# Windowed attention with one exponential block a head: own keys and the tile in front added together

## The chip, the cores and the metric

The kernel runs on one core of a Trainium2 chip. The metric is the time of the whole program on the device in microseconds, the median of several runs.

## The reference

Three stages, one behind the other, for 4 batches of 768 tokens (3072 rows in all):

```
# attention, 8 heads of 64, window 128, 4 sink keys
scores = q @ k.T / sqrt(64)
keep   = (pos_k < 4) | ((pos_q - pos_k >= 0) & (pos_q - pos_k < 128))
a      = exp(where(keep, scores, -1e9) - max); a = a / (sum(a) + 1e-9)
x      = a @ v                                     # 3072 x 512
# SoLU block
h      = x @ w_in                                  # 3072 x 1024
solu   = h * exp(h - max) / (sum + 1e-9)
x2     = ((solu - mean) / sqrt(var + 1e-6) * g_ln) @ w_out
# one expert of eight for each token
e, g   = argmax and its softmax weight of x2 @ w_gate
out    = g * (relu(x2 @ w1[e]) @ w2[e])
```

All is float32.

## The kernel before

The rows are cut into 24 tiles of 128 tokens, six for each batch. Attention, the SoLU block and the routing run as one pipeline over the tiles (0 to about 510 us); the experts follow, expert by expert. Iteration t of the pipeline works on three tiles: attention of tile t + 1 (called `a`), the first product m1 and the layer norm of tile t, and the second product m2 of tile t - 1; the row of tile t - 2 is ranked and sent to its expert by an indirect DMA. Iteration -1 has attention alone; iteration 0 has no m2 and also prepares w_out and the gate's weights (`scale_out`, `out_high`, `out_low`, `wprime`). The last iteration with attention is t = 22.

Each engine has its own `iteration` function, an order written out by hand, and semaphores tie them. Each engine takes its instructions in that order; a wait holds all that stands behind it on that engine.

Window attention of a tile has two key tiles: its own and the one in front, with 4 sink columns between, so a head's block `prob` is 128 x 260: columns 0 to 127 for the tile in front, 128 to 131 sinks, 132 to 259 own. The heads go in four pairs p. For each pair: TensorE `qk` (the float32 product is made of a high and a low part of K, `KH` and `KL`), VectorE `mask_scores` (adds the mask, scales, takes the row's maximum), ScalarE `exps` (exponential and row sum), VectorE `invert`, GpSimd `normalise` (times the reciprocal), TensorE `flip` (two transposes a head into the PSUM bank `PT`, which holds one pair), ScalarE `move_pt` (copies the bank to `pts`). Then TensorE `pv` multiplies the transposed blocks with V of the tile in front, `vt[1 - par]`, and V of the tile, `vt[par]`, into `OT`:

```
pe.matmul(dst, vt[1 - par][:, h * D:h * D + D], pts[:, p, 2 * j * P:2 * j * P + P],
          start=(p == 0), stop=False, skip_group_check=True)
op = pe.matmul(dst, vt[par][:, h * D:h * D + D], pts[:, p, (2 * j + 1) * P:(2 * j + 2) * P],
               start=False, stop=False, skip_group_check=True)
```

TensorE's order in an iteration is: m1 first half, qk of pair 1, m1 to three quarters, flip 0, qk 2, rest of m1, rank, flip 1, qk 3, m2 0 to 18, flip 2, m2 18 to 36, flip 3, m2 36 to 48, the sinks' transpose, pv, transposes of the first half of the normalised block (`flip_solu`, L1312), the sinks' product, transposes of the second half, qk of pair 0 of the next tile.

The layer norm's chain: VectorE maxima (L888) of HB, ScalarE exp (L651), VectorE product (L906), in `solu` also `invert` of pair 3, statistics (L912, L914), sums (L919), GpSimd `norm_solu`: two operations on one column (L467, L469) and two scalings of 512 columns of `ubuf` (L473). After that GpSimd sends the row (L480) and makes K's low part for a later tile (L444). ScalarE copies the transposed block to `LTh` (L659) and VectorE takes the low part `LTl` (L923). VectorE's `split_q_low` (L974) makes the low part of Q of tile t + 2, which the last qk of the iteration needs. Next to the first tile VectorE also makes the low parts of w_in (`in_low`, L985).

SyncE loads; `load_v(a)` waits until pv of tile a - 1 is done.

## Time and profile before

| | |
|---|---|
| time, median of 3 runs | 897.43 us (896.6 to 900.86) |
| the profiled execution's own time | 898.7 us |
| its span, first to last instruction | 897.0 us |
| TensorE busy | 833.3 us, 93% |
| VectorE busy | 450.4 us, 50% |
| ScalarE busy | 436.7 us, 49% |
| GpSimd busy | 423.8 us, 47% |
| mean granted TensorE clock | 0.980 |

The span is that of one profiled execution. Shares of busy time are means over stages with different limits. PE is TensorE's matmul queue, DVE VectorE, ACT ScalarE, POOL GpSimd, SPq SyncE's DMA queue. TensorE's instructions are pipelined: the length of a record is longer than the distance to the next. In a timeline, `[0.15 <-DVE LTl L923]` says how long the engine had been idle and what released it. A row with x4 is four such instructions merged.

### The profile page before, as it was taken

The page shows a single profiled execution, that of the slowest core. Times are in us where ns is not written, and L with a number is a line of the kernel's source. Part 1 is how long each engine was busy: PE and PEld are TensorE (multiplying, and loading weights), DVE is VectorE, ACT ScalarE, POOL GpSimd, SP SyncE. Part 2 cuts the span into 40 slices and gives each one's busy share as a digit, 9 for nine tenths or more (in the row PEclk, how much of TensorE's full clock was granted, in tenths as well). Part 3 has the DMA queues.
Part 4 walks back from the last instruction along what each step waited for, and adds up shares of the span by engine and source line. Part 5 has one row for each costly group of instructions (what it writes and reads, how often), then busy time and mean ns, then how long its engine had stood idle before and what let it go on. Part 6 is the DMA issues. An engine that isn't in the chain of part 4 may idle for free.

```text
span 897.0 us, 17128 instructions
## 1 busy us (share of the span) xinstructions
PE 833.3 (93%) x5349; PEld 710.5 (79%) x5350; DVE 450.4 (50%) x1545; ACT 436.7 (49%) x1031; POOL 423.8 (47%) x538
## 2 busy tenths in 40 slices
PE   3999999999999999999997399999999999996995
PEld 2579888999888998889986278888888888874884
DVE  4876677776777766767756631321312314133120
ACT  5665666765666656667554042422423324243221
POOL 4875655566555566555644515061150610638400
PEclk9999999999999999999998699999999999998998
DMA  9742343333443223341016354161251612545110
GB/s 274 208 107 61 95 106 96 73 73 73 109 102 86 72 73 97 97 102 49 25 36 200 132 208 140 48 212 47 100 162 44 210 59 66 191 138 185 47 38 21
DMA packets 39022, 95.63 MB, mean 107 GB/s; under 512 B 5677, under 2 KB 7725, under 8 KB 38960
## 3 DMA queue, kind: packets, MB, share of 16 engines
q1 hardware_dynamic: 30624, 74.62, 29.8%
q0 software_dynamic: 4160, 12.61, 3.6%
q10 hardware_dynamic: 4176, 7.63, 3.2%
q8 instruction: 31, 0.51, 0.3%
q14 instruction: 31, 0.25, 0.1%
HBM read 80.14 MB, written 15.76 MB: 107 GB/s over the span
## 4 chain that ended last, share of the span: by engine, by line
PE 81%; DVE 5%; ACT 4%; POOL 3%; issue 3%; DMA 2%; SPq 1%; ACTq 0%; POOLq 0%; DVEq 0%
PE HB L1425 16%; PE XB L1297 15%; PE HB L1271 14%; PE bank L1446 12%; PE bank L1450 6%; PE bank L1235 3%; PE bank L1435 3%; PE bank L1220 2%; PE bank L1237 2%; PE bank L1221 2%; DVE LTl L923 2%; PE bank L1210 2%; PE bank L1211 2%; PE HB L1312 2%; ACT LTh L659 2%
## 5 line engine op out<-in xcount | busy, mean ns | idle before, releaser
L450 POOL TENSOR_SCALAR prob<-prob,rinv 128x260 f32<-128x260 f32 x192 | 90.8, 484 | 174.3 <-DVE rinv L872 174.3
L1181 DVE TENSOR_TENSOR hTl<-bank,hTh 128x512 fp32r<-128x512 f32 x56 | 38.8, 692 | 184.0 <-ACT hTh L819 180.2
L609 ACT ACTIVATE prob<-prob,nmax 128x260 f32<-128x260 f32 x192 | 96.8, 508 | 43.6 <-DVE nmax L855 41.8
L566 POOL DMA_INDIRECT out<-yr,ids x28 | 28.8, 1029 | 165.4 <-issue 165.4
L814 ACT ACTIVATE hbuf<-HB 128x512 f32<-128x512 f32 x56 | 33.4, 597 | 123.5 <-PE HB L1425 123.5
L542 POOL TENSOR_TENSOR WL<-est,WH 128x1024 fp32r<-128x1024 f32 x32 | 77.4, 2418 | 2.7
L540 POOL TENSOR_SCALAR WH<-est 128x1024 fp32r<-128x1024 f32 x32 | 34.8, 1086 | 89.9 <-DMA est<-w 89.8
L855 DVE CUSTOM_DVE_ANT_0 prob<-bank,mask 128x260 f32<-128x260 f32 x192 | 74.7, 425 | 4.2 <-PE bank L1211 3.0
L617 ACT COPY pts<-bank 128x512 f32<-128x512 f32 x96 | 55.8, 581 | 41.5 <-PE bank L1221 41.2
L923 DVE TENSOR_TENSOR LTl<-HB,LTh 128x512 fp32r<-128x512 f32 x48 | 33.1, 690 | 84.1 <-ACT LTh L659 84.0
L1446 PE MATMUL bank<-WH,hTh 128*128 128x512 f32 x224 | 64.5, 410 | 8.6 <-POOL WL L542 8.6
L832 ACT ACTIVATE yr<-bank,gates 128x512 f32 x28 | 19.3, 688 | 105.8 <-PE bank L1450 105.8
L1210 PE MATMUL bank<-KH,qs 128*128 128x260 f32 x192 | 57.9, 322 | 11.0 <-POOL mask L401 10.8
L1425 PE MATMUL HB<-WH,x2h 128*128 128x512 f32 x224 | 62.4, 401 | 4.8 <-DVE x2l L1167 2.6
L444 POOL TENSOR_TENSOR KL<-kraw,KH 128x1056 fp32r<-128x1056 f32 x24 | 60.2, 2507 | 5.0 <-ACT KH L596 4.4
L1425 PE MATMUL HB<-WL,x2h 128*128 128x512 f32 x224 | 62.2, 400 | 0.0
L1446 PE MATMUL bank<-WL,hTh 128*128 128x512 f32 x224 | 61.8, 398 | 0.0
L1425 PE MATMUL HB<-WH,x2l 128*128 128x512 f32 x224 | 61.6, 397 | 0.0
L1297 PE MATMUL XB<-WOL,LTh 128*128 128x260 f32 x384 | 60.3, 291 | 0.0
L1297 PE MATMUL XB<-WOH,LTl 128*128 128x260 f32 x384 | 60.1, 290 | 0.0
L1271 PE MATMUL HB<-WIH,xTh 128*128 128x512 f32 x192 | 53.9, 402 | 4.3 <-DVE LTl L923 4.1
L1450 PE MATMUL bank<-WH,hTl 128*128 128x512 f32 x224 | 56.8, 396 | 0.0
(170 smaller groups left out, 2098.8 us busy)
## 6 DMA issues: line engine op xcount, KB each, us to landing
est<-w SPq DMA_DIRECT2D x64, 512.0 KB, 4.4
kraw<-kT SPq DMA_DIRECT2D x48, 264.0 KB, 4.3
qraw<-qT SPq DMA_DIRECT2D x48, 256.0 KB, 5.2
xs<-routed ACTq DMA_DIRECT2D x29, 257.0 KB, 2.7
vt<-v SPq DMA_DIRECT2D x24, 256.0 KB, 3.1
routed<-padrow SPq DMA_DIRECT2D x8, 257.0 KB, 3.2
wst<-w_in SPq DMA_DIRECT2D x4, 512.0 KB, 7.1
wso<-w_out SPq DMA_DIRECT2D x4, 512.0 KB, 6.9
```

The lines of the kernel that those rows point to most:

```text
L444: pool.tensor_tensor(KL[:, :, cols], kraw[par][:, :, :], KH[:, :, cols], ALU.subtract).then_inc(k_low, 1)
L450: pool.tensor_scalar(prob[:, h, :], prob[:, h, :], rinv[:, h:h + 1], 1.0, ALU.mult, ALU.mult).then_inc(normed, 1)
L542: pool.tensor_tensor(WL[par][:, c, :], est[c % STAGE][:, :], WH[par][:, c, :], ALU.subtract).then_inc(ew_lowp, 1)
L609: act.activation(prob[:, h, :], prob[:, h, :], ACT.Exp, bias=nmax[:, h:h + 1], scale=-1.0, accum_out=esum[:, h, 0:1]).then_inc(exped, 1)
L617: act.copy(pts[:, p, :], PT[:, :]).then_inc(pt_out, 1)
L855: dve.tensor_tensor_reduce(out=prob[:, h, :], in0=S[h % 2][:, 0:WIN], in1=mask[:, min(i, NMASK - 1), :], scale=-SCALE, scalar=3e38, op0=AL ...
L1210: pe.matmul(S[h % 2][:, 0:WIN], qs[par][:, h, :], KH[:, h, window_of(i)], start=True, stop=False)
L1271: op = pe.matmul(HB[:, n * DM:n * DM + DM], x[:, P * c:P * c + P], w[:, c, n * DM:n * DM + DM], start=(k, c) == ("hh", 0), stop=(k, c) == ...
L1297: op = pe.matmul(XB[:, n, 0:XH], x[:, P * c:P * c + P], w[:, c, n * XH:n * XH + XH], start=(k, c) == ("hh", 0), stop=(k, c) == ("lh", FC - 1))
L1425: op = pe.matmul(HB[:, n * DM:n * DM + DM], x[:, P * c:P * c + P], w[par][:, c, n * DM:n * DM + DM], start=(k, c) == ("hh", 0), stop=(k, c ...
L1446: pe.matmul(OT[:, :], hTh[:, P * f:P * f + P], w[:, DC + f // 2, (f % 2) * DM:(f % 2) * DM + DM], start=(j == 0 and k == "hh" and c == 0), ...
L1450: op = pe.matmul(OT[:, :], hTl[:, P * f:P * f + P], WH[par][:, DC + f // 2, (f % 2) * DM:(f % 2) * DM + DM], start=False, stop=(f == FC - 1))
```

## The change

A key of the own tile is kept at or below the diagonal, one of the tile in front above it, so the two halves of a head's block never overlap. GpSimd's `normalise` now adds the half of the tile in front into the own half (both heads of a pair in one instruction) once the exponentials are there, and then scales sinks and own half alone (132 columns). `flip` transposes this one block: one transpose a head, four heads into the PSUM bank, so that there are two flips a tile with four transposes each, two copies `move_pt`, and a new `keep_prev` on VectorE behind each, which multiplies the bank by a 0/1 mask `below` and so writes the part of the tile in front beside the copy. The product becomes (both parts) x V + (part in front) x (V in front - V): `v_differ` on GpSimd subtracts V from V of the tile in front, in place, at the start of each tile; it waits for V's load. The number of value products stays. The masks for the sink columns of the first two tiles are made in another way, at the start.

The order changes too: flip 0 (heads 0 to 3) stands where flip 1 stood, flip 1 (heads 4 to 7) where flip 3 stood. ScalarE copies behind the exponentials of pair 2, and behind `split_q_high`. VectorE's first `keep_prev` stands in `solu` ahead of the statistics, the second behind `weigh`, and `split_q_low` now waits until GpSimd has normalised the block; `scale_out(3)` stands behind it. The diff (semaphores' declarations and the sinks' masks left out):

```diff
--- before.py
+++ after.py
@@ -91,6 +91,7 @@
         vsraw = sb(one, "vsraw", [P, H * D], F32)
         vs = sb(one, "vs", [P, H * D], F32R)
         mask = sb(one, "mask", [P, NMASK, WIN], BF16)
+        below = sb(one, "below", [P, P], BF16)
         attn_end = nc.sbuf_base
         WIH = sb(one, "WIH", [P, DC, F], F32R)
         WIL = sb(one, "WIL", [P, DC, F], F32R)
@@ -408,15 +413,23 @@
...
+            def make_below():
+
+                pool.memset(below[:, :], 1.0).then_inc(below_made, 1)
+                pool.wait_ge(below_made, 1)
+                pool.affine_select(out=below[:, :], in_=below[:, :], compare_op=ALU.is_gt, fill=0.0,
+                                   base=0, pattern=[[-1, P]], channel_multiplier=1).then_inc(below_made, 1)
 
             def make_routing():
 
@@ -445,9 +458,22 @@
 
             def normalise(a, p):
 
+                pool.wait_ge(exped, H * a + 2 * p + 2)
+                both = slice(2 * p, 2 * p + 2)
+                pool.tensor_tensor(prob[:, both, P + NS:WIN], prob[:, both, P + NS:WIN], prob[:, both, 0:P], ALU.add).then_inc(merged, 1)
+                pool.wait_ge(merged, HP * a + p + 1)
                 pool.wait_ge(inverse, HP * a + p + 1)
                 for h in (2 * p, 2 * p + 1):
-                    pool.tensor_scalar(prob[:, h, :], prob[:, h, :], rinv[:, h:h + 1], 1.0, ALU.mult, ALU.mult).then_inc(normed, 1)
+                    pool.tensor_scalar(prob[:, h, P:WIN], prob[:, h, P:WIN], rinv[:, h:h + 1], 1.0, ALU.mult, ALU.mult).then_inc(normed, 1)
+
+            def v_differ(a, par):
+
+                pool.wait_ge(v_in[par], 16 * (a // 2 + 1))
+                if a == 0:
+                    pool.wait_ge(dve_const, 5)
+                else:
+                    pool.wait_ge(weighted, HP * a)
+                pool.tensor_tensor(vt[1 - par][:, :], vt[1 - par][:, :], vt[par][:, :], ALU.subtract).then_inc(v_step, 1)
 
             def copy_sinks(a):
 
@@ -491,6 +517,7 @@
                 first = t == -1
                 second = t == 0
                 if att:
+                    v_differ(t + 1, 1 - par)
                     normalise(t + 1, 0)
                     if first:
                         normalise(t + 1, 1)
@@ -522,6 +549,7 @@
             make_mask(1)
             split_low(0, 0, 0)
             make_mask(2)
+            make_below()
             iteration(-1, 1, 1, True, False, False)
             make_routing()
             iteration(0, 0, 2, True, True, False)
@@ -610,11 +638,11 @@
                                    accum_out=esum[:, h, 0:1]).then_inc(exped, 1)
 
             def move_pt(a, p):
-                act.wait_ge(transposed, HP * a + p + 1)
+                act.wait_ge(transposed, 2 * a + p + 1)
 
                 if a > 0:
-                    act.wait_ge(weighted, HP * (a - 1) + p + 1)
-                act.copy(pts[:, p, :], PT[:, :]).then_inc(pt_out, 1)
+                    act.wait_ge(weighted, HP * (a - 1) + 2 * p + 2)
+                act.copy(pts[:, 2 * p, :], PT[:, :]).then_inc(pt_out, 1)
 
             def move_sinks(a):
                 act.wait_ge(sink_T, a + 1)
@@ -711,15 +739,14 @@
                 if row and moe:
                     gate(t - 2)
                 if att:
+                    exps(t + 1, 2)
                     move_pt(t + 1, 0)
-                    exps(t + 1, 2)
                     if i == 1:
                         sink_high(t + 1)
                     if first:
                         split_k_high(t + 2, par, i)
                     if second:
                         out_high(1)
-                    move_pt(t + 1, 1)
                 if last:
                     expert_high(0, 0, range(0, 2))
                 if moe:
@@ -730,19 +757,15 @@
                     gate(t - 1)
                 if att:
                     exps(t + 1, 3)
-                    if first:
-                        move_pt(t + 1, 2)
                     if i is not None:
                         split_q_high(t + 2, par)
                     if t == 1:
 
                         act.wait_ge(w_prime, 1)
                         split_k_high(t + 3, 1 - par, ahead)
-                    if not first:
-                        move_pt(t + 1, 2)
+                    move_pt(t + 1, 1)
                     if second:
                         out_high(2)
-                    move_pt(t + 1, 3)
                     move_sinks(t + 1)
                     if second:
                         out_high(3)
@@ -850,7 +873,7 @@
                     dve.wait_ge(scores, H * a + h + 1)
                     if h == 2 * p and a > 0:
 
-                        dve.wait_ge(transposed, HP * (a - 1) + p + 1)
+                        dve.wait_ge(transposed, 2 * (a - 1) + p // 2 + 1)
                         dve.wait_ge(sink_copied, SINK_STEPS * a)
                     dve.tensor_tensor_reduce(out=prob[:, h, :], in0=S[h % 2][:, 0:WIN],
                                              in1=mask[:, min(i, NMASK - 1), :],
@@ -870,6 +893,15 @@
                 if a > 0:
                     dve.wait_ge(normed, H * (a - 1) + 2 * p + 2)
                 dve.reciprocal(rinv[:, cols], rden[:, cols]).then_inc(inverse, 1)
+
+            def keep_prev(a, p):
+
+                if a == 0:
+                    dve.wait_ge(below_made, 2)
+                dve.wait_ge(pt_out, 2 * a + p + 1)
+                heads = lambda x: x.rearrange("k (h q) -> k h q", h=4)
+                dve.tensor_tensor(heads(pts[:, 2 * p + 1, :]), heads(PT[:, :]),
+                                  below[:, None, :].to_broadcast([P, 4, P]), ALU.mult).then_inc(pt_prev, 1)
 
             def invert(a, p):
                 guard(a, p)
@@ -908,6 +940,7 @@
                 dve.reduce_sum(lnst[:, 16:17], lnst[:, 20:23], AX.X).then_inc(ln_step, 1)
                 if with_invert:
                     invert(t + 1, 3)
+                    keep_prev(t + 1, 0)
                 dve.wait_ge(ln_step, at + 1)
                 dve.bn_stats(lnst[:, 2:8], ubuf[:, 0:DM])
                 dve.wait_ge(ln_step, at + 3)
@@ -1062,8 +1095,11 @@
                     solu(t, att)
                 elif att:
                     invert(t + 1, 3)
+                    keep_prev(t + 1, 0)
                 if row and moe:
                     weigh(t - 2, par)
+                if att:
+                    keep_prev(t + 1, 1)
                 if last:
                     expert_low(0, 0, range(2, DC))
                     choose(t - 1)
@@ -1071,6 +1107,9 @@
                 if second:
                     scale_out(2)
                 if att and i is not None:
+                    if moe:
+
+                        dve.wait_ge(lnp_step, LNP_STEPS * t + 4)
                     split_q_low(t + 2, par)
                 if second:
                     scale_out(3)
@@ -1212,29 +1251,29 @@
 
             def flip(a, p):
 
-                if HP * a + p > 0:
-                    pe.wait_ge(pt_out, HP * a + p)
-                for j in range(2):
-                    h = 2 * p + j
+                if 2 * a + p > 0:
+                    pe.wait_ge(pt_prev, 2 * a + p)
+                for j in range(4):
+                    h = 4 * p + j
                     pe.wait_ge(normed, H * a + h + 1)
-                    pe.transpose(PT[:, 2 * j * P:2 * j * P + P], prob[:, h, 0:P], ident[:, :])
-                    op = pe.transpose(PT[:, (2 * j + 1) * P:(2 * j + 2) * P], prob[:, h, P + NS:WIN], ident[:, :])
+                    op = pe.transpose(PT[:, j * P:j * P + P], prob[:, h, P + NS:WIN], ident[:, :])
                 op.then_inc(transposed, 1)
 
             def pv(a, p, par):
 
-                pe.wait_ge(pt_out, HP * a + p + 1)
+                pe.wait_ge(pt_prev, 2 * a + p // 2 + 1)
                 if p == 0:
-                    pe.wait_ge(v_in[par], 16 * (a // 2 + 1))
+                    pe.wait_ge(v_step, a + 1)
                     if a > 0:
 
                         pe.wait_ge(xT_low, a)
                 for j in range(2):
                     h = 2 * p + j
                     dst = OT[D * j:D * j + D, P * p:P * p + P]
-                    pe.matmul(dst, vt[1 - par][:, h * D:h * D + D], pts[:, p, 2 * j * P:2 * j * P + P],
+                    cols = slice((h % 4) * P, (h % 4) * P + P)
+                    pe.matmul(dst, vt[1 - par][:, h * D:h * D + D], pts[:, 2 * (p // 2) + 1, cols],
                               start=(p == 0), stop=False, skip_group_check=True)
-                    op = pe.matmul(dst, vt[par][:, h * D:h * D + D], pts[:, p, (2 * j + 1) * P:(2 * j + 2) * P],
+                    op = pe.matmul(dst, vt[par][:, h * D:h * D + D], pts[:, 2 * (p // 2), cols],
                                    start=False, stop=False, skip_group_check=True)
                 op.then_inc(weighted, 1)
 
@@ -1345,7 +1384,6 @@
                 if moe:
                     m1(t, 12, 18)
                 if att:
-                    flip(a, 0)
                     qk(a, 2, par, i)
                 if moe:
                     m1(t, 18, 24)
@@ -1354,20 +1392,15 @@
                 if second:
                     wprime(0)
                 if att:
-                    flip(a, 1)
+                    flip(a, 0)
                     qk(a, 3, par, i)
                 if second:
                     wprime(1)
-                if x2:
-                    m2(t - 1, 0, 18)
-                if att:
-                    flip(a, 2)
-                if second:
                     wprime(2)
                 if x2:
-                    m2(t - 1, 18, 36)
-                if att:
-                    flip(a, 3)
+                    m2(t - 1, 0, 36)
+                if att:
+                    flip(a, 1)
                 if second:
                     wprime(3)
                 if x2:
```

## Rows read from the trace of the kernel before

**Rows 1.** Chain that ended last, share of the span by engine

```profile
PE 81%; DVE 5%; ACT 4%; POOL 3%; issue 3%; DMA 2%; SPq 1%; ACTq 0%; POOLq 0%; DVEq 0%
```

**Rows 2.** TensorE by stretch: from:to, length, busy (matmuls), clock, DMA share, GB/s

```profile
29.15:52.80 23.65, 22.21 (x134) 1.00 0.60 156
...
73.10:471.40 398.30, 394.54 (x3167) 1.00 0.32 80
...
262.89:281.84 18.95, 18.80 (x152) 1.00 0.33 77
```

**Rows 3.** Timeline of TensorE, two transposes of one flip: start, length

```profile
275.66 0.27 PE L1220 MATMUL bank<-ident,prob 128*128 128x128 f32 x1
275.77 0.27 PE L1221 MATMUL bank<-ident,prob 128*128 128x128 f32 x1
```

**Rows 4.** Timeline, the turn from one tile to the next

```profile
279.69 0.66 PE L1312 MATMUL HB<-ident,ubuf 128*128 128x128 f32 x4
...
280.39 0.58 ACT L659 CAST LTh<-HB 128x512 fp32r<-128x512 f32 x1 [2.27 <-PE HB L1312]
...
281.00 0.69 DVE L923 TENSOR_TENSOR LTl<-HB,LTh 128x512 fp32r<-128x512 f32 x1 [3.73 <-ACT LTh L659]
...
281.84 1.16 PE L1271 MATMUL HB<-WIH,xTh 128*128 128x512 f32 x4 [0.15 <-DVE LTl L923]
```

**Rows 5.** Timeline of VectorE, ScalarE and GpSimd in the tile 262.89 to 281.84

```profile
267.51 0.49 ACT L609 ACTIVATE prob<-prob,nmax 128x260 f32<-128x260 f32 x1
...
270.10 0.69 DVE L888 TENSOR_REDUCE lnst<-HB 128x1 f32<-128x512 f32 x1 [0.84 <-PE HB L1271]
270.64 0.59 ACT L617 COPY pts<-bank 128x512 f32<-128x512 f32 x1 [0.60 <-PE bank L1221]
...
274.00 0.67 DVE L912 BATCH_NORM_STATS2 lnst<-ubuf 128x6 f32<-128x512 f32 x1
...
275.79 0.57 POOL L467 TENSOR_TENSOR pw<-lnst,half 128x1 f32<-128x1 f32 x1
...
276.06 1.22 DVE L974 TENSOR_TENSOR qs<-qraw,qs 64x1024 fp32r<-64x1024 f32 x1
...
276.46 0.95 POOL L469 TENSOR_SCALAR pw<-lnst,pw 128x1 f32<-128x1 f32 x1
277.52 1.51 POOL L473 TENSOR_SCALAR ubuf<-ubuf,pw 128x512 f32<-128x512 f32 x2
...
279.20 1.12 POOL L480 DMA_INDIRECT routed<-xrow,posu  x1 [0.17 <-issue]
...
280.35 2.47 POOL L444 TENSOR_TENSOR KL<-kraw,KH 128x1056 fp32r<-128x1056 f32 x1
```

**Rows 6.** Timeline of GpSimd, the last tile that has attention work

```profile
466.02 0.26 POOL L469 TENSOR_SCALAR pw<-lnst,pw 128x1 f32<-128x1 f32 x1
```

**Rows 7.** Costliest groups: shapes, count, busy us, mean ns, idle before

```profile
L450 POOL TENSOR_SCALAR prob<-prob,rinv 128x260 f32<-128x260 f32 x192 | 90.8, 484 | 174.3 <-DVE rinv L872 174.3
```

**Rows 8.** DMA issues: count, KB each, median us to landing

```profile
vt<-v SPq DMA_DIRECT2D x24, 256.0 KB, 3.1
```

**Rows 9.** Timeline of VectorE: W_in's low halves in t = -1, a batch's sink subtraction

```profile
25.53 5.08 DVE L985 TENSOR_TENSOR WIL<-wst,WIH 128x1024 fp32r<-128x1024 f32 x3 [0.67 <-ACT WIH L678]
...
253.45 0.68 DVE L980 TENSOR_TENSOR vs<-vsraw,vs 32x512 fp32r<-32x512 f32 x1
```

**Rows 10.** Timeline, end of iteration t = 0 and start of t = 1

```profile
46.55 1.23 POOL L461 TENSOR_TENSOR sinkp<-prob,sinkp 128x32 f32<-128x32 f32 x1
...
48.57 0.89 DVE L992 TENSOR_SCALAR wso<-wso,gcol 128x512 f32<-128x512 f32 x2 [0.91 <-DMA wso<-w_out]
...
48.78 1.91 POOL L473 TENSOR_SCALAR ubuf<-ubuf,pw 128x512 f32<-128x512 f32 x2
...
49.50 1.05 ACT L683 CAST WOH<-wso 128x1024 fp32r<-128x1024 f32 x1 [0.52 <-DVE wso L992]
...
52.70 1.16 PE L1271 MATMUL HB<-WIH,xTh 128*128 128x512 f32 x4 [0.16 <-DVE LTl L923]
```

More of the change, by code:

```diff
@@ L184, in pipeline_kernel @@
         normed = sem("normed")
+        merged = sem("merged")
+        below_made = sem("below_made")
         transposed = sem("transposed")
         pt_out = sem("pt_out")
+        pt_prev = sem("pt_prev")
+        v_step = sem("v_step")
         weighted = sem("weighted")
@@ L409, in make_mask @@
                 pool.wait_ge(pool_const, n + 3)
-                if i == 0:
-                    pool.memset(own[:, 0:n_sink] if n_sink else sinks, 0.0 if n_sink else MASKED).then_inc(pool_const, 1)
-                elif i == 1:
-                    pool.memset(prev[:, 0:n_sink] if n_sink else sinks, 0.0 if n_sink else MASKED).then_inc(pool_const, 1)
-                else:
-                    pool.memset(sinks, 0.0 if n_sink else MASKED).then_inc(pool_const, 1)
-                if i <= 1:
-                    pool.wait_ge(pool_const, n + 4)
-                    pool.memset(sinks, MASKED).then_inc(pool_const, 1)
+                if i <= 1:
+                    pool.memset(sinks, MASKED).then_inc(pool_const, 1)
+                    pool.wait_ge(pool_const, n + 4)
+                    window_sinks = (own, prev)[i][:, 0:max(n_sink, 1)]
+                    pool.tensor_scalar(sinks[:, 0:max(n_sink, 1)], window_sinks, 0.0, MASKED,
+                                       ALU.is_equal if n_sink else ALU.is_le, ALU.mult).then_inc(pool_const, 1)
+                else:
+                    rest = sinks[:, n_sink:NS] if n_sink < NS else sinks
+                    pool.memset(rest, MASKED if n_sink < NS else 0.0).then_inc(pool_const, 1)
+            def make_below():
[3 more added lines that the diff above has]
+                                   base=0, pattern=[[-1, P]], channel_multiplier=1).then_inc(below_made, 1)
             def make_routing():
```

## The prediction

> **What bounds the kernel now.** I began with the chain of waits that ended last: TensorE holds 81% of it, in the expert part as well as in the pipelined part [rows 1]. Then I cut the span into stretches by the start of the first-layer products (m1) of successive tiles. From 73.10 to 471.40 there are 21 tiles in 398.3 us, 18.97 us each, and TensorE is busy for 394.5 of them; one such tile, 262.89 to 281.84, has 18.80 of 18.95 us busy [rows 2]. The iteration t = 0, 29.15 to 52.80, is different: 23.65 us for less TensorE work, 22.21 busy [rows 2]. So in 21 tiles work taken off TensorE's queue is worth its own time, as long as no other chain becomes late, and in the first two or three iterations it is worth nothing, and what ends there last has to be read by itself.
>
> In the steady tile two chains run close beside TensorE. The first is the turn of the tile: the transposes of the first half of the normalised block at 279.69, the ScalarE copy at 280.39, the VectorE subtraction (LTl) at 281.00, and m1 of the next tile at 281.84 [rows 4]. The second is the layer norm: the maximum of m1's second half (270.10), exp, product, statistics (274.00), GpSimd's small operations (275.79, 276.46), and its two scalings of ubuf, 277.52 to 279.03 [rows 5]. The first of these ends at about 278.28, and the transposes that need it start at 279.69 [rows 4, 5]: 1.4 us of slack. It is TensorE's own queue that sets the tile.
>
> **What is removed.** Sixteen transposes a tile become eight. Successive transposes start 0.11 us apart (275.66, 275.77) [rows 3]; a record's 0.27 us is its length in the pipeline, not its cost. 8 x 0.11 = 0.88 us a tile. Of this one flip (0.44) falls in front of m1's end and two flips less one behind it (0.44). ScalarE loses two copies of 0.59 [rows 5], which nothing waits for.
>
> **What is added on GpSimd.** No row shows a two-head addition. A subtraction of 1056 columns takes 2.47 us [rows 5], 2.34 ns a column; 256 columns are 0.60 by that, and with a start-up of some 0.15 I take 0.74 (bounds 0.6 and 0.9). v_differ is 512 columns: 1.2 to 1.3. Normalising a head takes 0.484 at 260 columns [rows 7] and a 512-column scaling takes 0.755 (1.51 for two) [rows 5]: 1.1 ns a column, so 132 columns are 0.34. A pair of heads is then 0.74 + 0.68 = 1.42 instead of 0.94. But the addition needs only the exponentials and can run while VectorE makes the reciprocals, which the old normalise waited for.
> At the tile's start GpSimd ends the K subtraction at 282.82 [rows 5], 1 us into the tile; at the new pace 1.5 us in. V is issued when the values have been weighted and lands in 3.1 us (median) [rows 8], about 1 us in, so v_differ runs from 1.5 to 2.8, the first pair is done near 4.2, and the second, whose exponentials come at 5.2 (268.0 and the read of the sum behind it) [rows 5], near 6.7. m1 used to end 7.0 in (the maximum behind it starts 7.2 in [rows 5]); now 0.44 earlier, so that the first flip wants heads 0 to 3 between 6.64 and 6.97. No stall; if V landed 2 us later there would be one of 0.3.
>
> **What is added on VectorE.** keep_prev reads 512 columns of PSUM and one SBUF tensor, as the LTl subtraction does: 0.69 each [rows 4], twice a tile. The first sits in the layer norm chain, in front of the statistics. That chain starts 0.44 earlier (m1 ends 0.44 earlier, and the copy of the first flip takes the place of the copy at 270.64 [rows 5]), so the statistics begin at 274.00 - 0.44 + 0.69 = 274.25. The first copy and its mask are done there, and the second flip, at 275.66 - 0.88 = 274.78, may overwrite the bank: 0.4 us to spare.
> The second keep_prev: flip ends 275.2, copy to about 276.05, VectorE free at 276.5, done 277.2; the last two pairs of the value products want it near 277.7. Hidden by 0.5 us.
>
> **The moved subtraction of Q.** split_q_low (276.06, 1.22 us) now waits for GpSimd's normalisation. In the old tile the GpSimd operation on one column beside it takes 0.95 us (276.46) [rows 5]; in the last attention tile, where there is no Q to split, the same operation takes 0.26 (466.02) [rows 6]. So it was held until the subtraction ended, and 0.69 us comes back in the very chain that keep_prev lengthens by 0.69. The scalings end at 279.03 - 0.44 + 0.69 - 0.69 = 278.6. Then VectorE splits Q from 278.65 to 279.87. Waiting behind it are the LTl subtraction, whose input is ready at 280.1 (281.00 - 0.88), and TensorE's first score product, at about 280.1. Slack 0.1 to 0.25 us: just hidden. So m1 of the next tile starts at 281.84 - 0.88, and the tile takes 18.07.
> In the three tiles of this stretch that open a batch VectorE also has the sink subtraction, 0.68 [rows 9], in front of the product. It makes the second flip wait some 0.4 and puts split_q_low past the LTl subtraction's time; there I count 0.47 gained.
> Steady part: 18 x 0.88 + 3 x 0.47 = 17.3 us.
>
> The new position of split_q_low also puts it beside the indirect DMA of the rows (279.20, starting 0.17 after the scalings end) [rows 5]. No row of before shows the two together. The Trainium skill (SBUF — State Buffer, Who interferes with whom) says that the port pair of VectorE and GpSimd is held for a whole instruction by whoever starts first, and that a VectorE instruction with two SBUF inputs takes it against GpSimd reads; held that way round it would make the rival below, and held by VectorE it costs nothing. The sum takes nothing for it: a semaphore wakes VectorE in some 0.05 us, ahead of GpSimd's 0.17.
>
> **The first iterations lose.** In t = -1 VectorE must now pass both keep_prev before it splits Q and W_in. The second is done near 24.3, the K subtraction of GpSimd (2.47 us, starting near 22.8) holds split_q_low until 25.3, and then it and four W_in subtractions of 1.2 each (as split_q_low in [rows 5]) run to 31.5, where they ended at 30.6 (25.53 + 5.08) [rows 9]. So x_low and the masks behind it are about 1 us later, and so is iteration 0, which hangs on them through ScalarE and GpSimd. In iteration 0 GpSimd is the late one: three pairs of heads at +0.48 on its path give 1.4, and the sink subtraction, 1.23 long beside split_q_low (46.55) [rows 10] and some 0.25 free of it, gives 1.0 back. The normalisation ends at 50.69 (48.78 + 1.91) + 1.0 + 1.4 - 1.0 = 52.1.
> Behind it now stand, one after another, split_q_low (1.22), scale_out(3) (0.89), ScalarE's out_high(3) (1.05) [rows 10], and only then ScalarE's copy of the transposed block, since it is behind out_high(3) in its queue: 55.3. The old ones ran at 48.57 and 49.50, beside the normalisation. From that copy to m1 it is 1.45 us (280.39 to 281.84) [rows 4]: m1 of t = 1 at 56.75 instead of 52.70 [rows 10], 4.0 us late. GpSimd's out_low(2) could slip in between split_q_low and scale_out(3) and hold the latter 2.4 us more; two scale_out instructions back to back kept GpSimd out (1.91 us for scalings that take 1.51) [rows 5, 10], so I take 4.25, bounds 1 and 6.5. In t = 1 GpSimd, late with out_low(2) and (3) and v_differ, holds the first flip by about what is saved: 0.
>
> **Sum.** -17.3 + 4.25 = -13.0 us. The profiled execution took 898.7 (span 897.0), which gives 885.7; from the median, 897.4, it is 884.4. I say 885.5. The part behind the attention moves as a whole.
>
> **Rivals.**
> A, the start costs little (1 us instead of 4.25: out_high(3) is not what ends last): 882. For it: iteration 0 has many chains and I have followed one. Against: the order of ScalarE's queue is fixed. 0.15.
> B, the turn of the tile binds. The slack behind split_q_low is 0.1 to 0.25 us; if the layer norm chain comes out 0.5 later than worked out (a keep_prev of 0.9, a slower wake-up, GpSimd late with the heads), half the gain goes: 21 x 0.45 - 4.25 = 5: 892.5. For it: it lies so close. Against: each duration has a near row. 0.2.
> C, slower: GpSimd's indirect DMA takes the port before VectorE. split_q_low then starts after it, at 278.6 + 0.17 + 1.12 = 279.9, ends at 281.1; the score products wait for it, LTl ends at 281.8 and m1 starts at 281.95. The tile takes 19.0 to 19.1, as long as before or 0.1 more; with the start's 4.25 the kernel takes 903. It decides as soon as the DMA starts before VectorE wakes. The skill's rule above would make this outcome if GpSimd started first. 0.07.
> D, V lands late at GpSimd (over 5 us) in many tiles or additions take 0.9: stalls of 0.2 at the first flip, 889.5. 0.08.
> The forecast, 881 to 890, has 0.5.
>
> **Range and chances.** 0.5% is 4.5 us, about what a measurement of this kernel can tell from no change. Forecast, A, D and over half of B lie beyond it: 0.83 faster, 0.1 the same, 0.07 slower. The range 879 to 893.5 leaves out C and the ends of B and of A. Bounds: -18.5 with a start of 1 and a gain also in t = 1; -5 with B.
>
> **What would show it.** TensorE: eight transposes a tile 0.11 apart and a tile of 18.07 us. GpSimd's one-column scaling 0.26 instead of 0.95. split_q_low ending 0.1 or more ahead of LTl's subtraction, no wait of TensorE for the Q split. keep_prev 0.69. m1 of t = 1 starting near 56.7, out_high(3) right behind scale_out(3). Wrong would be: TensorE waiting for Q's or the block's low half in each tile (B, C), split_q_low of 2 us beside the indirect DMA (C), or iteration 0 ending near 53 (A).

## The result: 0.4% faster, a quarter of the gain forecast

| | before | after |
|---|---|---|
| time, median (22 runs each) | 898.28 us (896.06 to 900.86) | 894.95 us (892.09 to 898.78) |
| ratio, 95% interval | | 0.9963 [0.9951, 0.9975] |
| profiled execution, own time and span | 898.7, 897.0 | 895.98, 894.3 |
| mean granted TensorE clock | 0.980 | 0.973 |

The change saves 3.3 us, less than the 4.5 us that I had set as the bound of "faster"; 885.5 us was forecast, in a range of 879 to 893.5. The page of after, engines and chain:

```profile
PE 824.0 (92%) x5157; PEld 694.3 (78%) x5158; DVE 493.1 (55%) x1593; ACT 413.4 (46%) x983; POOL 507.3 (57%) x660
```

```profile
PE 80%; DVE 5%; issue 4%; POOL 4%; ACT 3%; DMA 2%; SPq 1%; ACTq 0%; POOLq 0%; DVEq 0%
```

TensorE has 192 matmuls less (8 in each of 24 tiles), GpSimd is 84 us busier, and the chain looks as before [rows 1]. The gain has to be looked for by stretch. TensorE of after, cut at the starts of m1 of t = 0, 1, 2 and 23, then one steady tile, then the first twelve products of t = 1 (length, busy and count, granted clock, DMA share, GB/s):

```profile
27.99:58.86 30.87, 22.11 (x125) 0.97 0.55 138
58.86:82.48 23.62, 21.35 (x149) 0.90 0.27 62
82.48:469.15 386.67, 382.55 (x2999) 1.00 0.31 81
...
321.96:340.39 18.43, 18.25 (x143) 1.00 0.35 86
...
58.86:64.07 5.21, 5.21 (x12) 0.52 0.01 3
```

The 21 tiles of the steady part take 386.67 us instead of 398.30 [rows 2]: 18.41 each, 11.6 us gained where 17.3 were forecast. But m1 of t = 2 starts at 82.48 instead of 73.10 [rows 2]: 9.4 us lost where 4.25 were forecast. 9.4 - 11.6 = -2.2, and with 0.4 us behind the attention that is the 2.7 us between the two profiled executions. So both halves of the sum missed, by some 5 us each, in the same direction.

**The start.** Timeline of after, from the end of the layer norm of t = 0 to m1 of t = 1, and the same place one iteration later:

```profile
50.05 2.06 POOL L499 TENSOR_SCALAR ubuf<-ubuf,pw 128x512 f32<-128x512 f32 x2
...
52.08 2.35 POOL L512 TENSOR_TENSOR WOL<-wso,WOH 128x1024 fp32r<-128x1024 f32 x1
52.15 3.37 DVE L1007 TENSOR_TENSOR qs<-qraw,qs 64x1024 fp32r<-64x1024 f32 x1 [1.28 <-POOL ubuf L499]
55.54 0.88 DVE L1025 TENSOR_SCALAR wso<-wso,gcol 128x512 f32<-128x512 f32 x2
...
56.46 1.04 ACT L711 CAST WOH<-wso 128x1024 fp32r<-128x1024 f32 x1 [4.35 <-DVE wso L1025]
...
58.86 2.04 PE L1310 MATMUL HB<-WIH,xTh 128*128 128x512 f32 x4 [2.53 <-DVE LTl L956]
...
78.10 2.43 POOL L457 TENSOR_TENSOR KL<-kraw,KH 128x1056 fp32r<-128x1056 f32 x1
78.17 3.44 DVE L1007 TENSOR_TENSOR qs<-qraw,qs 64x1024 fp32r<-64x1024 f32 x1 [1.76 <-POOL ubuf L499]
```

The scalings (L499) end at 52.11, where 52.1 was forecast. What they release is VectorE's `split_q_low` (L1007), which waits on another engine; what stands behind them on GpSimd itself is `out_low(2)` (L512). GpSimd starts 0.07 us earlier, and the subtraction takes 3.37 us instead of the 1.22 of [rows 5]. `scale_out(3)` (L1025), `out_high(3)` (L711), the copy and m1 stand behind it in the order forecast. In t = 1 GpSimd's K subtraction (L457) does the same thing in the same 0.07 us. The Trainium skill (SBUF — State Buffer, Who interferes with whom) says that a VectorE instruction with two SBUF inputs contends with a GpSimd one that reads SBUF, and that whoever issues first has the pair for its whole instruction; these rows agree: 3.4 us is, to within 0.15, the rest of GpSimd's 2.35 or 2.43 and then the 1.2 of its own.

**The steady tile.** Timeline of after, the tile 321.96 to 340.39:

```profile
324.03 1.32 POOL L476 TENSOR_TENSOR vt<-vt 128x512 f32<-128x512 f32 x1
...
325.28 0.76 POOL L463 TENSOR_TENSOR prob<-prob 128x256 f32<-128x256 f32 x1
...
325.45 0.63 DVE L978 TENSOR_SCALAR onehot<-iota,lgst 128x8 bf16<-128x8 f32 x1
...
325.99 0.42 DVE L878 CUSTOM_DVE_ANT_0 prob<-bank,mask 128x260 f32<-128x260 f32 x1
...
327.64 0.74 POOL L463 TENSOR_TENSOR prob<-prob 128x256 f32<-128x256 f32 x1 [0.76 <-ACT prob L637]
328.47 0.73 POOL L467 TENSOR_SCALAR prob<-prob,rinv 128x132 f32<-128x132 f32 x2
...
328.62 0.96 PE L1259 MATMUL bank<-ident,prob 128*128 128x128 f32 x4
...
335.90 0.27 POOL L495 TENSOR_SCALAR pw<-lnst,pw 128x1 f32<-128x1 f32 x1
336.27 1.52 POOL L499 TENSOR_SCALAR ubuf<-ubuf,pw 128x512 f32<-128x512 f32 x2
...
337.82 1.22 DVE L1007 TENSOR_TENSOR qs<-qraw,qs 64x1024 fp32r<-64x1024 f32 x1 [1.66 <-POOL ubuf L499]
...
337.96 2.08 POOL L506 DMA_INDIRECT routed<-xrow,posu  x1 [0.17 <-issue]
...
339.56 0.69 DVE L956 TENSOR_TENSOR LTl<-HB,LTh 128x512 fp32r<-128x512 f32 x1 [0.51 <-ACT LTh L687]
```

The turn of the tile works as forecast: 0.27 us for the one-column scaling, `split_q_low` over 0.5 us ahead of the LTl subtraction. The loss sits 13 us earlier. VectorE's mark of the routed token, 128 x 8 numbers (L978), starts 0.17 us behind GpSimd's first addition (L463) and ends with it, 0.63 us instead of 0.23. Pair 1's masks, exponentials, addition and scalings follow later by as much, and the first flip, four transposes that take 0.66 us back to back, takes 0.96 while it waits for heads 2 and 3. Over the steady part, duration of the mark (min/median/max, ns) in before and in after, and what TensorE's weight loads waited for in after (us in all, times, longest):

```profile
L945 DVE TENSOR_SCALAR onehot<-iota,lgst x21: 230/231/233, 76.6 to 456.0; 128x8 bf16<-128x8 f32 x21
```

```profile
L978 DVE TENSOR_SCALAR onehot<-iota,lgst x21: 231/621/799, 86.0 to 454.6; 128x8 bf16<-128x8 f32 x21
```

```profile
PEld bank L1259 <- POOL prob L467: 3.9, 18, 0.2
```

These waits are not spread evenly, and they sort the tiles of after. In 15 tiles the mark takes 0.59 to 0.80 us, the first flip waits for the normalised heads, and the tile takes 18.42 to 18.72 us. (The three of these that open a batch have a second such wait, at their second flip.) In the other six (t = 2, 3, 6, 12, 18 and 22) the mark takes 0.23 to 0.36, neither flip waits for GpSimd, and the tile takes 18.05 to 18.17: there the 18.07 of the forecast came true. TensorE in one of the six, t = 2:

```profile
82.48:100.53 18.05, 17.90 (x143) 1.00 0.25 65
```

### The profile page after: what moved, and what is told of

It is laid out like the page before. It is cut to its first block, busy times and chain, and to the rows that moved or that the text cites. A ratio compares the mean times of both kernels' runs of the same rounds, so it can differ in the third digit from the quotient of the medians.

```text
span 894.3 us, 16916 instructions
## 1 busy us (share of the span) xinstructions
PE 824.0 (92%) x5157; PEld 694.3 (78%) x5158; DVE 493.1 (55%) x1593; ACT 413.4 (46%) x983; POOL 507.3 (57%) x660
## 4 chain that ended last, share of the span: by engine, by line
PE 80%; DVE 5%; issue 4%; POOL 4%; ACT 3%; DMA 2%; SPq 1%; ACTq 0%; POOLq 0%; DVEq 0%
PE HB L1458 16%; PE XB L1336 14%; PE HB L1310 14%; PE bank L1479 12%; PE bank L1483 6%; PE bank L1259 3%; PE bank L1468 3%; PE bank L1274 3%; PE bank L1276 2%; PE bank L1249 2%; PE bank L1250 2%; DVE LTl L956 2%; PE HB L1351 2%; ACT LTh L687 1%; PE bank L1445 1%
## 5 line engine op out<-in xcount | busy, mean ns | idle before, releaser
L463 POOL TENSOR_TENSOR prob<-prob 128x256 f32<-128x256 f32 x96 | 70.7, 736 | 64.4 <-ACT prob L637 64.0
L467 POOL TENSOR_SCALAR prob<-prob,rinv 128x132 f32<-128x132 f32 x192 | 70.3, 378 | 10.8 <-DVE rinv L895 1.3
L457 POOL TENSOR_TENSOR KL<-kraw,KH 128x1056 fp32r<-128x1056 f32 x24 | 59.2, 2467 | 5.1 <-ACT KH L624 4.4
L1310 PE MATMUL HB<-WIL,xTh 128*128 128x512 f32 x192 | 56.9, 398 | 0.8 <-DVE WIL L1018 0.8
L1007 DVE TENSOR_TENSOR qs<-qraw,qs 64x1024 fp32r<-64x1024 f32 x24 | 34.8, 1448 | 41.6 <-POOL ubuf L499 37.0
L1336 PE MATMUL XB<-WOH,LTh 128*128 128x260 f32 x384 | 55.1, 287 | 2.1 <-DVE LTl L956 1.4
```

The lines of the kernel that those rows point to most:

```text
L457: pool.tensor_tensor(KL[:, :, cols], kraw[par][:, :, :], KH[:, :, cols], ALU.subtract).then_inc(k_low, 1)
L463: pool.tensor_tensor(prob[:, both, P + NS:WIN], prob[:, both, P + NS:WIN], prob[:, both, 0:P], ALU.add).then_inc(merged, 1)
L467: pool.tensor_scalar(prob[:, h, P:WIN], prob[:, h, P:WIN], rinv[:, h:h + 1], 1.0, ALU.mult, ALU.mult).then_inc(normed, 1)
L1310: op = pe.matmul(HB[:, n * DM:n * DM + DM], x[:, P * c:P * c + P], w[:, c, n * DM:n * DM + DM], start=(k, c) == ("hh", 0), stop=(k, c) == ...
L1336: op = pe.matmul(XB[:, n, 0:XH], x[:, P * c:P * c + P], w[:, c, n * XH:n * XH + XH], start=(k, c) == ("hh", 0), stop=(k, c) == ("lh", FC - 1))
```

## The experiments

Each experiment was timed in five rounds beside the kernel before; the rows of before and after are those of the result. m1 columns are starts in the profiled execution; "tile" is the mean distance of the 20 starts of m1 behind that of t = 3, so the tile t = 2 is not in it.

| kernel | median us | ratio to before, 95% | m1, t = 1 | m1, t = 2 | tile us |
|---|---|---|---|---|---|
| before | 898.28 | 1 | 52.70 | 73.10 | 18.97 |
| after | 894.95 | 0.9963 [0.9951, 0.9975] | 58.86 | 82.48 | 18.43 |
| Q's wait gone | 892.51 | 0.9949 [0.9932, 0.9966] | 58.31 | 78.37 | 18.47 |
| Q's wait from t = 2 on | 892.43 | 0.9943 [0.9930, 0.9955] | 58.21 | 79.30 | 18.42 |
| mark late | 890.21 | 0.9912 [0.9897, 0.9928] | 58.71 | 81.33 | 18.16 |
| `v_differ` late | 905.34 | 1.0094 [1.0078, 1.0110] | 58.75 | 81.67 | 18.90 |
| GpSimd held back at the start | 889.52 | 0.9913 [0.9895, 0.9931] | 56.35 | 77.73 | 18.40 |
| before with Q's wait | 902.94 | 1.0066 [1.0047, 1.0084] | 56.13 | 77.95 | 18.97 |
| held back and mark late | 884.37 | 0.9868 [0.9849, 0.9888] | 56.51 | 77.85 | 18.16 |
| transposes doubled | 906.31 | 1.0104 [1.0086, 1.0123] | 58.91 | 81.81 | 18.99 |

Of the eight experiments the first four ran on one chip (before 898.18 there), the last four on another (897.18).

**Q's wait gone.**

```diff
                 if att and i is not None:
-                    if moe:
-
-                        dve.wait_ge(lnp_step, LNP_STEPS * t + 4)
                     split_q_low(t + 2, par)
```

> The changed kernel with one wait less: split_q_low no longer waits for GpSimd's normalisation, in any iteration. Port theory (VectorE and GpSimd hold each other up where two of their instructions read SBUF at the same time): the losses of iterations 0 and 1 shrink, m1 of t = 2 starts 4 to 6 us earlier than 82.48; in the steady tiles split_q_low runs beside the scalings of ubuf and holds them about 1 us, which makes the tile 0.1 to 0.3 us longer than 18.43 (2 to 6 us in all). Whole kernel 890 to 895. Rival (the start is lost to the merged blocks and keep_prev themselves, not to the moved subtraction): m1 of t = 2 stays at 81 to 83, and the kernel is 896 to 900.

Measured: 2.4 us off the median, m1 of t = 2 4.1 us earlier, tiles 0.04 us longer. A steady tile of it, timeline:

```profile
332.56 1.22 DVE L1007 TENSOR_TENSOR qs<-qraw,qs 64x1024 fp32r<-64x1024 f32 x1
332.63 2.55 POOL L499 TENSOR_SCALAR ubuf<-ubuf,pw 128x512 f32<-128x512 f32 x2
```

Now VectorE is first by 0.07 us, and the scalings pay 1.0 us (1.52 in after). The indirect DMA, no longer beside the subtraction, is back at 1.11 us (median of 21) from 2.08. So the wait is worth only 0.04 us a tile, where 0.1 to 0.3 was expected. At the start the port was lost all the same: m1 of t = 1 came only 0.55 us earlier.

**Q's wait only where a row is sent, from t = 2 on** (`if row:` instead of `if moe:`).

> The changed kernel with the wait of split_q_low kept from t = 2 on and left out in t = 0 and 1 only. Port theory: out_low(2) and K's subtraction no longer get the port before split_q_low, so m1 of t = 1 starts near 56 instead of 58.86 and m1 of t = 2 near 76.5 instead of 82.48; the tiles behind stay at 18.43. Kernel 889 to 890. Rival (start lost to the added work itself): less than 1 us changes, 894 to 895.

A miss. The median is 892.4, m1 of t = 1 starts at 58.21, not near 56, and m1 of t = 2 at 79.30, not near 76.5. Its timeline at the end of t = 0:

```profile
52.32 2.78 POOL L512 TENSOR_TENSOR WOL<-wso,WOH 128x1024 fp32r<-128x1024 f32 x1 [0.52 <-ACT WOH L711]
...
52.90 2.88 DVE L1025 TENSOR_SCALAR wso<-wso,gcol 128x512 f32<-128x512 f32 x2
...
55.81 1.04 ACT L711 CAST WOH<-wso 128x1024 fp32r<-128x1024 f32 x1 [3.35 <-DVE wso L1025]
```

With `split_q_low` out of the way, `out_low(2)` holds the next VectorE instruction, `scale_out(3)`, 2.88 us instead of 0.88. So the wait of the Q split by itself is not what costs at t = 0; GpSimd's long subtraction in front of whatever VectorE owes is. VectorE is through with `scale_out(3)` at 55.8 here and at 56.4 in after.

**The mark late.** The marking instruction of `choose` (now a function `mark` of its own, left out here) moved behind pair 1's masks; nothing else.

```diff
...
                 if row and moe:
-                    choose(t - 2)
+                    choose(t - 2, late=att)
                 if att:
                     mask_scores(t + 1, 1, at)
+                if row and moe and att:
+                    mark(t - 2)
```

> The changed kernel with one VectorE instruction of one column block (the expert's mark, 128 x 8) moved behind the masking of pair 1. Port theory: this instruction is held by GpSimd's first addition (0.63 us instead of 0.23), and everything behind it up to the first flip is late by 0.3 to 0.4; moved, the tile goes from 18.43 to about 18.1 and the kernel to 888 to 890. Rival (GpSimd's queue is late, with v_differ at its head): the tile stays at 18.4 and the kernel at 894 to 895.

Measured: 890.2, tiles of 18.16. Timeline of a steady tile, and the mark over the steady part:

```profile
322.49 0.74 POOL L463 TENSOR_TENSOR prob<-prob 128x256 f32<-128x256 f32 x1
...
323.18 0.23 DVE L982 TENSOR_SCALAR onehot<-iota,lgst 128x8 bf16<-128x8 f32 x1
...
325.64 0.63 PE L1265 MATMUL bank<-ident,prob 128*128 128x128 f32 x4
```

```profile
L982 DVE TENSOR_SCALAR onehot<-iota,lgst x21: 224/227/483, 86.9 to 450.2; 128x8 bf16<-128x8 f32 x21
```

The mark takes 0.23 us again, the four transposes 0.63, and from t = 2 on no wait of a flip for GpSimd is left in the list of waits. One small instruction moved is worth 0.28 us a tile, 5.5 us over these 20: nearly all of the 5.7 us that the steady part lacked. The median lies just above the 888 to 890 expected. The tile t = 2, which is not among the 20, took 19.67 us in the profiled execution instead of 18.05: behind an idle of 1.7 us TensorE's granted clock was lower at its start, from 81.33 to 86.00:

```profile
81.33:86.00 4.67, 4.67 (x15) 0.63 0.82 199
```

**`v_differ` between pair 2 and pair 3 from t = 2 on.** The other way to part the two: GpSimd's addition was to come 1.3 us earlier instead of the mark later.

```diff
                 if att:
-                    v_differ(t + 1, 1 - par)
+                    if not row:
+                        v_differ(t + 1, 1 - par)
                     normalise(t + 1, 0)
...
+                    if row:
+                        v_differ(t + 1, 1 - par)
                     normalise(t + 1, 3)
```

> The changed kernel with v_differ moved, from t = 2 on, from the head of GpSimd's tile to between the pairs 2 and 3, where GpSimd is idle for 1.5 us. Queue theory: the first flip no longer waits, tile 18.1, kernel 888 to 890. Port theory: the first addition then runs at 2.1 to 2.8 us in the tile and the scalings to 3.6, so the mark at 3.5 is held 0.1 at most: the same gain. What tells is the mark's time in the trace (0.23 or 0.33 instead of 0.63) beside the GpSimd idle time in front of the second addition, which the port theory has at over 1 us. If v_differ in its new place holds back pair 3, the second flip is late instead and the tile stays at 18.3 or more.

Both theories missed by 15 us. The mark took 0.23 to 0.36 us and the first flip was in time or waited 0.2 at most, but the tiles took 18.90. Timeline of one, and TensorE's largest wait from 100 to 470 us (total, times, longest):

```profile
336.27 1.29 POOL L476 TENSOR_TENSOR vt<-vt 128x512 f32<-128x512 f32 x1
...
336.40 1.18 DVE L1004 TENSOR_TENSOR seen<-seen,onehot 128x8 bf16<-128x8 bf16 x1
```

```profile
PEld bank L1262 <- DVE pts L906: 11.6, 18, 1.3
```

At its new place `v_differ` meets another small two-input instruction of VectorE, the sum of the marks (`seen`, 0.16 us in after), and holds it 1.18. The layer norm's product, the statistics and `keep_prev` stand behind it, and the second flip waits up to 1.3 us for the bank: late, as the expectation allowed, but by `keep_prev` and not by pair 3. That the held `seen` is the cause is read from this order; no run moved it. It agrees with the mechanism and says nothing against the mark: the held instruction's own length plays no part, only what GpSimd has just begun.

**GpSimd held back at the start.** GpSimd's two long subtractions wait until VectorE has done its part, in t = 0 and t = 1 alone.

```diff
                     send_row(t - 2, par)
+                if t == 1:
+                    pool.wait_ge(q_low, t + 3)
...
             iteration(0, 0, 2, True, True, False)
+            pool.wait_ge(q_low, 3)
+            pool.wait_ge(w_scaled, 8)
             out_low(2)
```

> The changed kernel with GpSimd held in two places: out_low(2) waits until split_q_low and scale_out(3) of t = 0 are done, and K's subtraction of t = 1 until split_q_low of t = 1 is. Port theory: split_q_low takes 1.22 instead of 3.37 and 3.44, m1 of t = 1 starts at 56.7 (the figure of the prediction's chain) instead of 58.86, TensorE's granted clock does not fall there, m1 of t = 2 starts at 75.5 to 77 instead of 82.48, tiles behind 18.43. Kernel 888 to 890. Rival (the start is lost to work on the path): m1 of t = 1 and 2 move less than 1 us, and the waits put on GpSimd make it 895 to 897.

Timeline, and TensorE in t = 1:

```profile
51.78 1.22 DVE L1011 TENSOR_TENSOR qs<-qraw,qs 64x1024 fp32r<-64x1024 f32 x1 [0.67 <-POOL ubuf L499]
53.03 0.88 DVE L1029 TENSOR_SCALAR wso<-wso,gcol 128x512 f32<-128x512 f32 x2
54.06 4.76 POOL L512 TENSOR_TENSOR WOL<-wso,WOH 128x1024 fp32r<-128x1024 f32 x2 [2.31 <-DVE wso L1029]
...
56.35 1.17 PE L1314 MATMUL HB<-WIH,xTh 128*128 128x512 f32 x4 [0.30 <-DVE LTl L960]
...
75.24 1.22 DVE L1011 TENSOR_TENSOR qs<-qraw,qs 64x1024 fp32r<-64x1024 f32 x1 [1.75 <-POOL ubuf L499]
...
77.73 1.15 PE L1314 MATMUL HB<-WIH,xTh 128*128 128x512 f32 x4 [0.15 <-DVE LTl L960]
```

```profile
56.35:77.73 21.38, 18.81 (x150) 1.00 0.33 84
```

With the port given in the order that the prediction assumed, m1 of t = 1 starts at 56.35 (56.75 forecast), and m1 of t = 2 at 77.73 instead of 82.48 (75.5 to 77 expected). GpSimd stands idle 2.3 us for it and by the two ratios the kernel gains 0.5% on after.

**Before with the wait alone**: the kernel before, with only the wait in front of `split_q_low`.

> The kernel before with one part of the change alone: split_q_low waits for GpSimd's normalisation. Port theory: GpSimd's column operation takes 0.26 instead of 0.95 and the scalings end 0.7 us earlier in each tile, which TensorE does not need there, so the tiles stay at 18.95 to 19.0; the indirect DMA takes 2.1 instead of 1.12; in t = 0 and 1 out_low(2) and K's subtraction get the port first, m1 of t = 1 starts 4 to 5 us later than 52.70 and m1 of t = 2 6 to 9 us later than 73.10. Kernel 903 to 907. Rival (the moved subtraction is harmless, the start is lost to the merged blocks): 897 to 899.

Timeline at the end of t = 0, and in a steady tile:

```profile
49.33 2.37 POOL L486 TENSOR_TENSOR WOL<-wso,WOH 128x1024 fp32r<-128x1024 f32 x1
49.40 3.38 DVE L974 TENSOR_TENSOR qs<-qraw,qs 64x1024 fp32r<-64x1024 f32 x1 [2.97 <-POOL ubuf L473]
...
338.33 0.27 POOL L469 TENSOR_SCALAR pw<-lnst,pw 128x1 f32<-128x1 f32 x1
...
340.39 2.09 POOL L480 DMA_INDIRECT routed<-xrow,posu  x1 [0.17 <-issue]
```

The same pair, 0.07 us apart, without any addition or new transposes: 3.4 us at t = 1 and 4.85 at t = 2, less than the 4 to 5 and 6 to 9 that I had expected (part of the second may be TensorE's granted clock, 0.93 over t = 1 there). It makes the kernel 0.66% slower. In the steady tile it gives back the 0.69 us of the one-column scaling, and the tile stays at 18.97: shortening the layer norm's chain alone buys nothing, because TensorE's queue sets the tile.

**Held back and mark late, together.**

> The changed kernel with both: GpSimd held in t = 0 and 1, and the expert's mark moved behind the masking of pair 1. If the two losses are separate they add: m1 of t = 2 at 75.5 to 77, tiles of 18.15, kernel 882 to 885, about where the prediction put the change. If the late start only shifts a loss that comes again later, 887 to 890.

TensorE over the 21 steady tiles:

```profile
77.85:459.04 381.19, 377.31 (x3000) 1.00 0.31 83
```

884.4 us, 1.3% faster than before and some 1% faster than after by the two ratios. The steady part gains 398.30 - 381.19 = 17.1 us and the start costs 4.75: near the forecast's own terms, 17.3 and 4.25.

**Each transpose issued twice** (in `flip`, the same call once more in front).

> The changed kernel with each of the eight transposes issued twice into the same place (the output is the same): TensorE has sixteen transposes a tile again, all else as changed. If TensorE's queue sets the tile, it takes 8 x 0.11 = 0.88 more less what was waiting at the first flip (0.3): tile 19.0 to 19.3, kernel 907 to 912. If another chain sets the tile, it stays near 18.5 and the kernel near 896.

Measured 906.3, just under the expectation, and 18.99 us a tile, 0.56 more than after for 8 x 0.11 = 0.88 us of queue. The first flip's wait for heads 2 and 3 (in 15 tiles of after) is gone from its list of waits; in after it had made four transposes 0.96 long instead of 0.63, and that is the other 0.3. It is gone for two reasons at once: the transposes take longer, and the mark is free again, 0.23 us at the median:

```profile
L978 DVE TENSOR_SCALAR onehot<-iota,lgst x21: 230/230/802, 85.3 to 465.1; 128x8 bf16<-128x8 f32 x21
```

Against the tiles of after whose mark takes 0.23 (18.05 to 18.07), the tiles of this kernel whose mark is free (18.95 at the median) cost 0.9 more, the full 0.88 us. So transposes are paid in full once nothing else is late, and after's tile was set in part by GpSimd.

## Why the prediction was wrong, step by step

**What bounds the kernel**: right. TensorE's queue sets the steady tile (before with the wait alone; transposes doubled), and the start has chains of its own.

**Eight transposes less, 0.88 us a tile**: right in price, 0.54 in effect. In the tiles of the last combined kernel, where neither collision is left, 0.81 is gained on the mean of all, 17.1 us where 17.3 were worked out.

**The price of each new operation**: right. The two-head addition takes 0.737 us by the mean of 84 (0.74), `v_differ` 1.31 (1.2 to 1.3), a scaling 0.377 (0.34), `keep_prev` 0.68 (0.69).

**The first flip gets its heads in time** ("No stall"): wrong, the first failing step. I laid GpSimd's pieces out along the tile and asked only what each waits for, not what VectorE does meanwhile. The second pair was to be done 6.7 us into the tile; it is done at 329.20, 7.2 us in. Two things make the difference. The mark, held 0.4 us, is shown by moving it. And GpSimd starts its first addition 3.3 us into the tile instead of 2.8, behind an indirect DMA of 2.08 us instead of 1.12. That this is what brings it beside the mark was not tried by itself, but the trace with the transposes doubled supports it: the longer tile lets GpSimd catch up, its first addition starts 2.9 us into most tiles, and there the mark takes 0.23. The stall is the size of rival D's (0.2 at the first flip, 889.5), but D's conditions did not hold: GpSimd waits for V twice in 24 tiles, and the addition takes 0.74.

**keep_prev and the layer norm's chain; the one-column scaling**: right, 0.27 instead of 0.95 us, with the slack behind `split_q_low` 0.5 us instead of 0.1 to 0.25. Rival B, the turn of the tile, did not come about.

**split_q_low ahead of the indirect DMA**: right in its order, so rival C did not come about, but "held by VectorE it costs nothing" left out that the DMA's 1 us more delays GpSimd's next tile (above).

**The first iteration's low parts about 1 us later**: too much. W_in's ended at 30.9 instead of 31.5, and x's came 0.3 us later than before.

**The start, 4.25 us**: wrong, the second failing step. Its chain was right: held back, the port's order gives 56.35 against 56.75. The step that failed is the place of `out_low(2)`. I saw that it "could slip in between split_q_low and scale_out(3)" and argued it away by two VectorE instructions back to back. It did not have to slip in: it stood directly behind the scalings on the engine that finished them, and VectorE had yet to be woken. That is 2.15 us in t = 0. The term "In t = 1 [...] 0" failed by the same race with the K subtraction: t = 1 takes 23.62 us instead of 20.40 before, 21.38 with GpSimd held back. So 2.2 of its 3.2 us are the race, and 1.0 is there even so, where 0 was forecast. In that run TensorE stands before the second half of the first flip of t = 1 much longer than the 0.9 us that the transposes save, behind `out_low`, `v_differ`, the first pair and the K subtraction in GpSimd's queue:

```profile
66.23 0.68 PE L1263 MATMUL bank<-ident,prob 128*128 128x128 f32 x2 [2.39 <-POOL prob L467]
```

So the wait is larger than the saving that I had set it equal to; no run took it away, and how the 1.0 us comes about in detail is not shown. Rival A, a start that costs 1 us, did not come about.

**TensorE's clock** had no term. In t = 1 of after the granted clock was 0.52, the lower of its two levels (1.2 of 2.4 GHz), for 5.2 us behind an idle of 2.5 us, and twelve products took 5.21 us, where with the clock at 1.00 they take 2.9 (56.35 to 59.27 with GpSimd held back). It cost little: from m1 to the end of the layer norm's scalings t = 1 takes 19.2 us in after (58.86 to 78.1) and 18.85 at full clock (56.35 to 75.2), since other engines end that iteration. It can cost more elsewhere: with the mark late the clock fell in t = 2, and that tile took 1.6 us more.

The range ended at 893.5, reached by letting the turn of the tile bind. Two mishaps of 5 us each at places that I had priced at nothing or next to it lay outside it; rival B's sum (892.5) came near the result by a mechanism that did not occur.

## What to carry to other kernels

When GpSimd gets new work, lay its instructions beside those of VectorE over the whole tile, the smallest too: one of 0.2 us with everything queued behind it is as exposed as a long one, and moving it a few instructions back may return what was lost (5 us here). A wait of VectorE for GpSimd's last operation can hand the port to whatever stands next in GpSimd's own queue; put something short there, or make it wait in turn. And a saving in a steady loop has to be set against its first iterations, where other orders hold: here they took back four fifths of it.

## What the runs showed that was not expected

- A race of 0.07 us decides 2.2 us: with both behind the same scalings, GpSimd's next instruction started at 52.08, 78.10 and 49.33 (in the kernel before with the wait), VectorE's at 52.15, 78.17 and 49.40.
- But the indirect DMA, next in GpSimd's queue in the same way, starts 0.17 us behind the scalings, and VectorE wins: 2.08 us (median of 21) instead of 1.12. It is 2.09 in the kernel before with the wait, and 1.11 in after without it. That the DMA instruction of GpSimd is held by a VectorE subtraction was in no row of before.
- A VectorE instruction on 8 columns is held as one on 1024: 0.23 became up to 0.80 us, 0.16 became up to 1.23.
- `keep_prev`, which reads PSUM and one SBUF tensor, ran beside GpSimd's work at 0.68 us on the mean of 42: it is not held. The Trainium skill (SBUF — State Buffer, Who interferes with whom) says that a VectorE instruction with at most one SBUF input, outside the modes that use two ports, does not contend with GpSimd; these rows agree. One SBUF tensor is no safeguard by itself: the mark and `scale_out` each read one, with one number for each row beside it, and are held all the same: 0.80 us instead of 0.23 for the mark, 2.88 instead of 0.88 for the two of `scale_out(3)`. In which mode they ran no trace shows.
